# Attention, expert routing and feed-forward in one kernel: slot positions earlier, output banks cleared by TensorE, order scatters moved

### What does this kernel compute?

```python
x = attention(q, k, v)                    # 4 x 8 heads x 576 x 64, windowed and dilated masks
x = x.transpose(0, 2, 1, 3).reshape(2304, 512)
logits = x @ w_gate                       # 8 experts, one chosen for each token
e_idx = argmax(logits); gate_w = softmax(logits)[e_idx]
scale = sigmoid(x @ w_output_gate)[e_idx] * gate_w
out[mask_e] = scale * (relu(x[mask_e] @ w1[e]) @ w2[e])     # for each expert e; F = 1024
h = out @ w_in                            # 512 x 2048
result = softplus(h) @ w_out              # 2048 x 512
```

### What was edited?

Three things change. VectorE computes the slot starts and the tokens' order positions before it scales the gathered tiles; the last steps from a position to an index of a scatter (order_indices) go into the first feed-forward group. The first clear of the four output banks is done by TensorE, which multiplies a tile of zeros: the same sixteen products as the old keep_busy, four more before the third gathered tile is transposed, and four after it. The 18 scatters of the order wait until four chunks of the feed-forward stage have had their first product. GpSimd's wait for the end of the routing gets a semaphore of its own, routes_read.

```diff
@@ gpsimd
                     if s == 1 and not h:
                         pool.wait_ge(sizes_ready, 1)
                         used = overflow_slots(pool)
-                        pool.wait_ge(positions_ready, 1)
+                        pool.wait_ge(routes_read, 1)
...
+            pool.wait_ge(positions_ready, 1)
+            pool.wait_ge(m_g1_done, 4)
             for t in range(NT):
                 pool.indirect_dma_start(
                     out=order_d, out_offset=bass.IndirectOffsetOnAxis(ap=position_i[:, t:t + 1], axis=0),
@@ tensor
-            def keep_busy():
+            def zero_outputs(times):
                 onehots = place_onehot[:, :, :].rearrange("p a b -> p (a b)")
-                with pe.Fori(0, 4):
-                    for n in range(4):
-                        nc.tensor.matmul(first_t_ps[0][:, :], onehots[:, 0:P], onehots[:, 0:SLOT + P], start=True, stop=True)
+                with pe.Fori(0, times):
+                    for k in range(KC):
+                        nc.tensor.matmul(yT_ps[k][:, :], zeros[:, :], onehots[:, 0:SLOT + P], start=True, stop=True)
 
             def first_transposes():
                 for j in range(TPS):
+                    if j == TPS - 1:
+                        zero_outputs(1)
                     pe.wait_ge(first_scaled, j + 1)
...
                         with pe.If_eq(kind, ENTRY):
                             block_sums()
-                            keep_busy()
+                            zero_outputs(4)
                 with pe.If_eq(kind, ENTRY):
                     first_transposes()
+                    zero_outputs(1)
                     pe.wait_ge(sizes_ready, 2)
                     pe.reg_load(next_kind, kinds_i[0:1, 0:1])
@@ vector
-            dve.sem_inc(y_zeroed, ZERO_CREDIT)
+            dve.sem_inc(y_zeroed, ZERO_CREDIT + KC)
+            nc.vector.memset(zeros[:, :], 0.0).then_inc(zeros_ready, 1)
...
-            for k in range(KC):
-                zero_y(k)
...
             V.tensor_copy(kinds_i[:, 0:SLOTS], SL["kind"][0:1, :]).then_inc(sizes_ready, 1)
-            for j in range(TPS):
-                scale_first(j)
-            split_lo(0, 1)
-            for k in range(KC):
-                row_lo(slice(0, 1), k, first_t_ps[k], k + 1)
-            split_lo(1, 2)
-            split_lo(2, 3)
             step(V.tensor_tensor_scan(X["counted"][:, :], ones[:, 0:E], count, 0.0, ALU.mult, ALU.add))
...
             step(V.reduce_sum(R["shift"][:, :], RE["tmp"][:, :, :], axis=AX.X))
-            step(V.tensor_tensor(R["position"][:, :], R["dest"][:, :], R["shift"][:, :], ALU.add))
-            step(V.tensor_copy(place_i[:, :], R["position"][:, :]))
...
-            V.tensor_copy(position_i[:, :], R["index"][:, :]).then_inc(positions_ready, 1)
+            V.tensor_tensor(position[:, :], R["dest"][:, :], R["shift"][:, :], ALU.add).then_inc(routes_read, 1)
+            for j in range(TPS):
+                scale_first(j)
+            split_lo(0, 1)
+            for k in range(KC):
+                row_lo(slice(0, 1), k, first_t_ps[k], k + 1)
+            split_lo(1, 2)
+            split_lo(2, 3)
...
+            def order_indices():
+                step(V.tensor_copy(position_i[:, :], position[:, :]))
+                step(V.tensor_scalar(position_i[:, :], position_i[:, :], P - 1, None, ALU.bitwise_and))
+                step(V.tensor_scalar(place_index[:, :], position_i[:, :], float(NT) - 1.0 / P, None, ALU.mult))
+                step(V.scalar_tensor_tensor(place_index[:, :], position[:, :], 1.0 / P, place_index[:, :],
+                                            ALU.mult, ALU.add))
+                V.tensor_copy(position_i[:, :], place_index[:, :]).then_inc(positions_ready, 1)
+
             def group_parts(g, more, first):
                 for f in range(FC2):
                     v = f + AHEAD
+                    if first and f == 2:
+                        order_indices()
```

More of the change, by code:

```diff
@@ L95, in build @@
         position_i = sb(ctx, "position_i", [P, NT], I32)
+        position = sb(ctx, "position", [P, NT])
+        place_index = sb(ctx, "place_index", [P, NT])
         token_ids = sb(ctx, "token_ids", [P, NT], I32)
@@ L131, in build @@
         block_row = sb(early, "block_row", [P, NT, BLOCKS], F16)
+        zeros = sb(early, "zeros", [P, P], F16)
         token_no = sb(early, "token_no", [P, NT], F16)
@@ L144, in build @@
         route = {n: sb(early, f"route_{n}", [P, NT]) for n in
-                 ("m", "first", "sum", "den", "dest", "shift", "position", "index")}
+                 ("m", "first", "sum", "den", "dest", "shift")}
         routee = {n: sb(early, f"routee_{n}", [P, NT, E]) for n in
@@ L220, in build @@
             exp_in_ready, exps_gate_done, route_done, block_tokens, sources_summed, sources_ready, \
-            half_sources_ready, scales_ready, positions_ready, order_written, \
+            half_sources_ready, scales_ready, positions_ready, routes_read, order_written, \
             out_rows_loaded = map(sem, (
@@ L225, in build @@
                 "block_tokens", "sources_summed", "sources_ready", "half_sources_ready",
-                "scales_ready", "positions_ready", "order_written",
+                "scales_ready", "positions_ready", "routes_read", "order_written",
                 "out_rows_loaded"))
-        sizes_ready = sem("sizes_ready")
+        sizes_ready, zeros_ready = sem("sizes_ready"), sem("zeros_ready")
         x_stored = [sem(f"x_stored{n}") for n in range(3)]
@@ L583, in _ @@
             pe.wait_ge(consts_ready, 1)
+            pe.wait_ge(zeros_ready, 1)
             pe.wait_ge(onehot_ready, len(GATES))
```

### Where does the old version spend its time?

One profiled execution on the slowest core, in us unless ns is written; L12 is line 12 of the kernel. 1 busy time (PEld: TensorE's weight loads), 2 busy tenths in 40 slices (PEclk: granted clock), 3 DMA queues, 4 the chain that ended last, 5 costly groups with the idle time before them and its releaser, 6 DMA issues.

```text
span 784.8 us, 14656 instructions
## 1 busy us (share of the span) xinstructions
PE 743.7 (95%) x5172; PEld 680.2 (87%) x5173; DVE 408.6 (52%) x858; ACT 377.8 (48%) x950; POOL 234.4 (30%) x230
## 2 busy tenths in 40 slices
PE   6999955899999999998999999999999999999996
PEld 4778843899999999998898998899899899999985
DVE  3767877556556777676733433433343334334332
ACT  6867740345545566554633533343353344335332
POOL 5323305546565588768600100010010000001001
PEclk9999986999999999999899999999999999999999
DMA  9979333556546667754100100010010000001001
GB/s 227 244 171 258 143 146 120 180 162 200 180 139 206 190 209 226 216 198 136 55 0 1 40 0 0 0 40 0 0 40 0 0 13 28 0 0 40 0 0 40
DMA packets 30082, 75.51 MB, mean 96 GB/s; under 512 B 4368, under 2 KB 12576, under 8 KB 30048
## 3 DMA queue, kind: packets, MB, share of 16 engines
q1 hardware_dynamic: 23440, 54.30, 23.6%
q0 software_dynamic: 5744, 16.04, 7.0%
q10 hardware_dynamic: 864, 4.74, 1.5%
HBM read 65.61 MB, written 9.46 MB: 96 GB/s over the span
## 4 chain that ended last, share of the span: by engine, by line
PE 90%; DVE 4%; DMA 2%; issue 1%; ACT 1%; POOL 1%; SPq 0%; DVEq 0%; ACTq 0%; POOLq 0%
PE bank L628 13%; PE bank L629 13%; PE bank L630 13%; PE bank L652 9%; PE bank L654 9%; PE bank L650 8%; PE bank L643 4%; PE bank L641 4%; PE bank L642 4%; PE bank L521 3%; PE bank L547 3%; PE bank L532 2%; PE bank L564 2%; PE bank L614 1%; DMA k_sb<-kT 1%
## 5 line engine op out<-in xcount | busy, mean ns | idle before, releaser
L1238 DVE SCALAR_TENSOR_TENSOR g_sb<-bank,soft 128x384 f32<-128x384 f32 x96 | 53.5, 557 | 235.4 <-ACT soft L924 235.4
L920 ACT ACTIVATE soft<-bank 128x384 f32<-128x384 f32 x96 | 47.2, 491 | 209.2 <-PE bank L630 208.4
L487 POOL DMA_INDIRECT out<-y_sb,out_rows_i x18 | 17.3, 960 | 375.0 <-ACT y_sb L931 371.4
L1107 DVE TENSOR_TENSOR w_lo<-raw,w_hi 128x1024 fp32r<-128x1024 f32 x68 | 92.7, 1364 | 51.2 <-ACT w_hi L842 45.3
L628 PE MATMUL bank<-x_parts,w_hi 128*128 (+1 forms) x352 | 111.0, 315 | 4.3 <-DVE w_lo L1107 2.5
L629 PE MATMUL bank<-x_parts,w_hi 128*128 (+1 forms) x352 | 110.5, 314 | 0.0
L630 PE MATMUL bank<-x_parts,w_lo 128*128 (+1 forms) x352 | 110.5, 314 | 0.0
L842 ACT ACTIVATE w_hi<-raw 128x1024 fp32r<-128x1024 f32 x68 | 71.8, 1058 | 50.8 <-PE bank L643 47.7
L641 PE MATMUL bank<-h_hi,w_hi 128*128 128x384 f32 (+3 forms) x256 | 80.6, 315 | 2.5 <-DVE h_lo L1127 2.5
L422 POOL TENSOR_SCALAR xs_sb<-landing 128x256 f32<-128x256 f32 x48 | 62.3, 1308 | 63.1 <-PE bank L614 63.0
L642 PE MATMUL bank<-h_hi,w_lo 128*128 128x384 f32 (+3 forms) x256 | 77.5, 303 | 0.0
(11 more groups left out here) (188 smaller groups left out, 1694.1 us busy)
## 6 DMA issues: line engine op xcount, KB each, us to landing
raw<-we SPq DMA_DIRECT2D x64, 512.0 KB
x_tokens<-x_sb ACTq DMA_DIRECT2D x6, 771.0 KB, 3.8
v_sb<-vw SPq DMA_DIRECT2D x12, 384.0 KB, 10.5
raw_m<-wm POOLq DMA_DIRECT2D x8, 512.0 KB, 5.2
raw<-wm SPq DMA_DIRECT2D x8, 512.0 KB
q_sb<-qT SPq DMA_DIRECT2D x12, 256.0 KB, 7.2
k_sb<-kT SPq DMA_DIRECT2D x12, 256.0 KB, 9.8
v_sb<-vw SPq DMA_DIRECT2D x4, 576.0 KB, 14.4
```

The costliest lines, as they stand in the source:

```text
L1107: nc.vector.tensor_tensor(w_lo[:, r, :], raw[:, r, :], w_hi[:, r, :].bitcast(F32), ALU.subtract).then_inc(w_lo_done, 1)
```

### How fast was the old version?

| | before |
|---|---|
| median of three runs | 783.87 us (783.13 to 787.48) |
| profiled execution, own time | 786.58 us |
| span of its profile | 784.8 us |
| mean granted TensorE clock | 0.983 |
| PE busy | 743.7 us, 95% of the span |
| DVE busy | 408.6 us, 52% |
| ACT busy | 377.8 us, 48% |
| POOL busy | 234.4 us, 30% |
| chain that ended last | PE 90%, DVE 4%, DMA 2%, issue 1%, ACT 1%, POOL 1% |

### Did it help?

About level: a run takes 0.47% less time than it did.

The changed kernel took 782.49 us (median of 15 runs, 779.94 to 785.34), and the kernel before, run beside it, 785.88 us (15 runs, 783.13 to 789.43). The ratio is 0.9953, with a 95% interval of 0.9937 to 0.9968: 2.5 to 5.0 us less, 3.7 at the middle. The first three runs of before had a median of 783.87, which was low for that kernel.

A forecast was written before the change was run, and what follows sets the result against it. The prediction took the gather to bound the expert-stage entry, with the gain behind it: 2.5 us from h_lo plus up to 1.4 from the clock, summing to 2.5 to 3.9 of 783.87, likeliest 3.3; 780.6 us, range 778.4 to 783.4.

The forecast's parts named there:

- the wait for the first h_lo: Expert-stage entry, behind the gather: with the position work gone, h_lo ends before TensorE is free, saving 2.5 us.
- the clears save nothing by themselves: Expert-stage entry: the four bank clears (1.60 us) end long before the gather; moving them only makes room for slot positions.
- hold TensorE's clock: Before the first expert product: clear products fill TensorE's gaps and hold the clock, up to 1.4 us more; over even odds.
- the gather lands when it did: Expert-stage entry: the gather's last third lands at 131.48 us and bounds this point.
- still meets the gather: Expert-stage entry: the first scaling slips to some 130.2 us, yet the third still meets the gather.
- unlikely way to the other side: Clear products at low clock push third transposes back 2 us; earlier start meets unlanded weights: 784.5 us; slower 0.05.
- The scatters gave nothing: Expert-stage end, TensorE waiting 3.93 us for x_parts: GpSimd makes none, so moving order scatters gains nothing and loses nothing.

### Why the prediction came out right in its sum, and where a step missed

The forecast was 3.3 us less, 780.6 from 783.87; measured were 3.4 us between the medians of 15 runs (782.49 against 785.88) and 3.7 by the ratio of 0.9953. The time itself came out 1.9 us above the forecast, about as much as the three runs that the forecast started from were low (783.87 against 785.88).

**The main cause is the wait for the first h_lo.** The first h_lo is the low part of the first hidden values, which VectorE makes; TensorE waits for it, with the high part h_hi, before it multiplies by the expert's second weights. The prediction said that VectorE's position work, from 137.37 to 141.0 us, stood in front of it, that TensorE waited 2.50 us for it, and that all 2.5 would be saved once the work was done ahead of the scaling of the gathered tiles. That is what happened: the changed kernel has no such wait. With the position block alone put back behind the weight splits, TensorE waited 2.6 us again and the kernel took 786.71 us, ratio 1.0012 (0.9996 to 1.0029), so the whole gain was gone, although clears by TensorE and late scatters were still there. Of the 4.6 us by which it lies above the changed kernel its profile puts 2.7 into the entry and 1.6 into half clock right behind the wait.

**Neither the early positions nor the clear products on TensorE showed a gain alone.** With everything changed but the positions the ratio was the 1.0012 above. With the positions early, but the clears back on VectorE and no extra products, the kernel took 785.43 us, ratio 0.9993 (0.9977 to 1.0009). The prediction had said that the clears save nothing by themselves and make room. The room was worth 0.4 us in the profile: the first expert product came 12.64 us behind the instruction that makes the source rows of the gather, and 12.26 in the changed kernel. The rest lies most likely in the clock, whose mean over the runs was 0.982 and not 0.987.

**The clock came on top.** The prediction gave the extra clear products a little over even odds to hold TensorE's clock, worth up to 1.4 us more. From 135 to 140 us the granted clock was 1.00 where it was 0.77, and of the 4.09 us by which the first product of h_hi came nearer to the first expert product (4.25 instead of 8.34), 2.50 are the wait and 1.59 the clock. Without the two extra rounds the same stretch took 6.71 us, at 0.50, and the kernel 783.89 us (ratio 0.9967). The size was about right, and the extra products are the reason, by the granted clock of whole executions, averaged over the runs of each kernel: 0.985 to 0.987 in the three kernels that had them, 0.982 and 0.983 in the two changed kernels without them, 0.984 in the kernel before. A single profile does not show this reliably. With the clears back on VectorE and no extra products the profiled execution had the full clock at the expert products too, but at 0.986 it was above all nine others of that kernel (0.980 to 0.983); and in the changed kernel with two tiles allocated elsewhere the clock fell during the clear products themselves (0.66 from 130 to 135 us) and was back afterwards. The Trainium skill's page "TensorE: Matmul & The Clock Gate", Part 1, says that the gate passes either half or all of the pulses and that the same kernel shows more or fewer slow products from run to run. The profiles here agree: expert products start every 0.32 us or every 0.17, the eight profiled kernels took 3.44 to 4.25 us for the same first stretch of the feed-forward stage, and the mean granted clock of the changed kernel lay between 0.985 and 0.989 in its 15 runs.

**The step that missed: the gather lands when it did.** The prediction said that the third tile "still meets the gather", which held: VectorE waited 1.46 us for it. But it put the landing itself where it was, so that the first expert product would not move. That product came 1.3 us later: 12.26 us behind the source rows instead of 10.96. In the profiled run the third gathered tile landed 5.6 us after its issue instead of 4.4. A shift of addresses was suspected and tested; the kernel before with its tiles shifted in the same way still showed 4.4, and the changed kernel with the old addresses 4.5. So in these two profiles the addresses alone did not do it, and why it is late in four of eight profiles is open: chance, or addresses together with another part of the change; neither was tried further. An early landing need not help either. In the one profile of the changed kernel with the old addresses the tile came early, but the four clear products ahead of the third transposes ran at half clock for 1.87 us and held the transposes back by about 1.1 us, and the first expert product was at 12.22 all the same. The prediction had this only as its unlikely way to the other side, at 2 us.

**The scatters gave nothing, as forecast.** The one line that makes them late, added to the kernel before, gave a ratio of 1.0008 (0.9990 to 1.0026). The 3.93 us that TensorE waited at the feed-forward entry in the profile of before looked like a cost of the scatters, since it was 3.23 in the changed kernel; but it was also 3.24 in the kernel before with only its tiles shifted, scatters unmoved. The 3.93 seem to be of that one execution.

**The sum.** Saved 2.50 and 1.59, given back 1.30: 2.8 us at the entry to the expert stage, where the forecast had 2.5 to 3.9 with nothing given back. That lies inside what the times allow (2.5 to 5.0 us). The remaining 0.9 us between it and the ratio's middle are not tied to any part, so that the sum of 3.3 comes so near to 3.4 is in part luck: 1.3 us were given back that it did not have.

### What carries over to other kernels?

Where an engine waits for a DMA with work still to do behind it, look for the first result that another engine waits for after the landing: small bookkeeping that stands in front of it belongs into the wait, and is worth no more than that second wait (2.5 us here). The waiting engine needs the room for it: with the bank clears still on VectorE the same move measured 0.5 us, inside the noise. Work that only fills an idle TensorE can hold the clock, but it stands in TensorE's queue; put ahead of the critical transposes, it delayed them by about 1.1 us in one profile, where the clock had given 1.6 in another. For effects under half a per cent, compare the stretch between two fixed instructions in several profiles; one span, or one median of three runs, says less than the change is worth. And compare the mean granted clock of a profiled execution with that of the other runs of its kernel before taking it for typical.

### What was not expected of the hardware?

- The routing reached source_i between 122.88 and 128.06 us in eight profiles, although what stands ahead of it is the same work but for one memset of 128x128 in four of them. This spread of 5 us is larger than the whole gain, and the execution with 128.06 also had the longest span, 790.7 us.
- The same indirect gather of 128 rows landed 4.1 to 4.5 us after its issue in four profiles and 5.3 to 5.7 in the other four, with issue times that agree to 0.02 us behind source_i.
- Four products of 128x512 in f16 took 1.03 us at the full clock and 1.87 us where the clock fell during them.
